# Sixteen sink columns turned ahead of the 128-column blocks of a group instead of behind them

## The chip, the core and the metric

The kernel runs on one core of a Trainium2 chip. The metric is the device time of one execution in microseconds (us). The core has five engines that run side by side and meet at semaphores: TensorE (PE; its weight loads are shown apart as PEld), VectorE (DVE), ScalarE (ACT), GpSimd (POOL) and SyncE (SP), which issues most of the DMAs. A matmul on PE is a pair: a weight load of the stationary operand (128 partitions by up to 128 columns), then a matmul that streams the moving operand past it. A *turn* is a transpose made with a matmul: the block to be turned is the stationary operand, an identity matrix the moving one.

## The reference

Three parts follow each other. The attention is the one that matters here: 2 batches, 8 heads, 768 positions, 64 dimensions a head; a query sees the last 128 positions and the first 4 ("sinks").

```python
scores = scale * np.matmul(q, k.transpose(0, 1, 3, 2))
keep = (pos[None, :] < 4) | ((rel >= 0) & (rel < 128))     # rel = query - key
a = softmax(np.where(keep, scores, -1e9))
attn = np.matmul(a, v)
...
theta = x @ w_theta;  y = w_tok_r . (x cos theta) + w_tok_i . (x sin theta)
u = x + y;  x2 = u + relu(u @ w_ch)
h = relu(x2 @ w_in);  g, v = halves of h;  v = w_spatial . norm(v) + b;  out = (g * v) @ w_out
```

## The kernel before

**The attention's tiles.** Two heads make a pair; each of 2 batches has 4 pairs, each of 6 tiles of 128 queries, 48 tiles m in all. Two tiles are a *group* g (24 groups: m = 2g and 2g + 1), two groups a *unit*. A tile's window of 128 positions reaches over two blocks of keys; the two triangles of scores that are seen complement one another, and DVE folds them into one 128-wide block of probabilities (`maxima`). For each head there are thus 128 folded columns and 4 sink columns. The probabilities of a group lie in one tile `probs[:, buffer, columns, head]`: 128 of the even tile, then 2 x 4 sink columns of both tiles side by side, then 128 of the odd tile, with the head as the innermost index. So a 128-column block of one head is read with a stride of two elements, the 16 sink values (2 tiles x 4 columns x 2 heads) without a gap.

**What PE does in a group.** `scores(m)` (L1204): three products of 64-row halves for each head. `times_v` (L1232): the products with v for the two tiles of two groups back, 64-column weight loads, two heads side by side. `turn_probs(m)` (L1214): two turns of 128 columns, one a head, into `pt_ps[m % 2]`; for the odd tile one more turn (L1216) of the 16 sink columns of both tiles, into columns 256 to 384 of `pt_ps[1]`. Then, in even groups, `turn_o` (L1252, four turns of a unit's output), in odd groups from 5 on `turn_x` (L1259, four turns of the normalised output).

**Who waits for whom.** The last matmul of `turn_probs` raises `s_pt`. DVE waits for it in `diagonal` (L903, it cuts the folded block to one triangle), ACT in `copy_pt` (L595, it copies the turned block out of PSUM; for the odd tile the sinks with it) and raises `s_ptc`, for which `times_v` waits. `s_exp` counts the exponentials (ACT, L576), two a tile. `scores(m)` waits until the exponentials of tile m - 2 are done, `turn_x` for DVE's normalising (L942), which in groups with g % 6 = 5 stands ahead of DVE's maxima and in the other odd groups behind them. POOL prepares the next pair's q and k (last step L464), of which `scores` waits for the fifth step.

**The order on PE** is written out by hand: the first tiles singly, from group 3 on by `group(g)`. Group g makes the scores of its tiles, multiplies v of group g - 2 and turns the probabilities of group g - 1. Behind the last group the theta products (L1181 to L1183) follow, and from there PE works through the later stages. Engines work their queues in order; semaphore waits stand in front of the first instruction that needs them.

Of the kernel before, what the change touches and what calls it, by code (L numbers as in the profile page):

```python
# [14 lines left out]
P = 128  # L15
# [20 lines left out]
SINKS = 4  # L36
WIN = 2 * P
# [3 lines left out]
FOLD = P + SINKS  # L41
# [14 lines left out]
def attn_moe_gmlp(nc, q_t, k_t, v_p, v_s, n_sink, window, w_theta, w_tok, w_ch, w_in, w_sp, b_spatial, w_out, out):  # L56
    ctx = ExitStack()
    with ctx:
        def sem(name):
            return ctx.enter_context(nc.semaphore(name))  # L60

        def at(name, offset, shape, dt):
            return nc.alloc_sbuf_tensor_at(name, shape, dt, offset=offset)
# [52 lines left out]
        probs = at("probs", o + 6144, [P, 2, 2 * FOLD, 2], F32)  # L116
# [88 lines left out]
        ident = at("ident", const_at, [P, P], F32)  # L205
# [19 lines left out]
        pt_ps = [banks[2][:, b, :] for b in range(2)]  # L225
# [23 lines left out]
        s_exp = sem("exp_done")  # L249
        s_pt = sem("pt_written")  # L250
        s_ptc = sem("pt_copied")
# [316 lines left out]
        def _(act):  # L568
# [41 lines left out]
            def total(u):  # L610

                _, row = place(u)
                act.wait_ge(s_exp, 2 * UNIT * (u + 1))
                if u >= 1:
                    act.wait_ge(s_rden, u)
                act.activation(den[:, :, :], sums[:, row:row + UNIT, :], ACT.Copy, bias=DEN_EPS).then_inc(s_den, 1)
# [218 lines left out]
        def _(dve):  # L835
# [233 lines left out]
            def add_y(turn):  # L1069
                _, b, n = z_of(turn)  # L1070
                dve.wait_ge(s_zused, turn + 1)
                part = (slice(None), slice(n, n + 1), slice(b * SEQ, (b + 1) * SEQ))
                dve.tensor_tensor(x_t[part].rearrange("p o (h t) -> p (o h) t", h=2),  # L1073
                                  banks[(turn + 1) % 2][:, :, 0:HALFSEQ],
                                  x_t[part].rearrange("p o (h t) -> p (o h) t", h=2), ALU.add).then_inc(s_u, 1)
# [102 lines left out]
        def _(pe):  # L1178
# [6 lines left out]
            def scores(m):  # L1185

                pair_no, i = divmod(m, TILES)
                b = pair_no % 2
                if pair_no == 0:
                    pe.wait_ge(s_first_lo, 2 if i < 2 else 3)  # L1190
                    if i >= 2:
                        pe.wait_ge(s_first_k, 1)
                else:
                    pe.wait_ge(s_split, 5 * pair_no)
                if m >= 2:
                    pe.wait_ge(s_exp, 2 * m - 2)
                last_tile = max(i - 1, 0) * STEP
                at_odd = SINKS * (m % 2)
                keys = slice(last_tile, last_tile + (FOLD + P if i else P))
                tile = slice(i * P, (i + 1) * P)  # L1200
                for part, (q_part, k_part) in enumerate(((q_lo[b], k_hi[b]), (q_hi[b], k_lo[b]), (q_hi[b], k_hi[b]))):
                    for h in range(2):
                        rows = slice(h * HD, (h + 1) * HD)
                        mm = pe.matmul(s_ps[m % 2][:, h, at_odd:at_odd + keys.stop - keys.start], q_part[rows, tile], k_part[rows, keys],  # L1204
                                       start=(part == 0), stop=(part == 2))
                        if part == 2:
                            mm.then_inc(s_sc, 1)

            def turn_probs(m):
                if m >= 2:  # L1210
                    pe.wait_ge(s_ptc, m - 1)
                for h in range(2):
                    pe.wait_ge(s_exp, 2 * m + h + 1)
                    mm = pe.transpose(pt_ps[m % 2][:, h * P:(h + 1) * P], probs[:, m // 2 % 2, (FOLD + SINKS) * (m % 2):(FOLD + SINKS) * (m % 2) + P, h], ident[:, :])  # L1214
                if m % 2:
                    mm = pe.transpose(pt_ps[1][0:4 * SINKS, WIN:WIN + P],  # L1216
                                      probs[:, m // 2 % 2, P:FOLD + SINKS, :].rearrange("p s h -> p (s h)"), ident[:, :])
                mm.then_inc(s_pt, 1)

            def times_v(first):  # L1220

                no, i = divmod(first, TILES)
                n, b = divmod(no, 2)
                pe.wait_ge(s_v[b], 32 * (n + 1))
                if first >= UNIT:
                    pe.wait_ge(s_oc, first // UNIT)

                def part(m, values, turned, start, stop):
                    cols = slice(m % UNIT * P, m % UNIT * P + P)
                    for h in range(2):  # L1230
                        rows = slice(h * HD, (h + 1) * HD)
                        mm = pe.matmul(o_ps[rows, cols], values[:, rows], turned[h], start=start, stop=stop)  # L1232
                    return mm

                for j in range(2):
                    m = first + j
                    pe.wait_ge(s_ptc, m + 1)
                    mm = part(m, v_raw[b][:, max(i + j - 1, 0), :], [p_t[j][:, h * P:(h + 1) * P] for h in range(2)], True,
                              i + j == 0)
                    if i + j:  # L1240
                        pe.wait_ge(s_vd, no + 1)
                        part(m, v_d[b][:, i + j - 1, :], [p_d[j][:, h, :] for h in range(2)], False, False)
                        pe.wait_ge(s_ptc, first + 2)
                        mm = part(m, v_sink[b][:, j, :], [p_t[1][:, WIN:WIN + P]] * 2, False, True)
                    mm.then_inc(s_pv, 1)

            def turn_o(u):
                pe.wait_ge(s_oc, u + 1)
                if u >= 1:
                    pe.wait_ge(s_xt, u)  # L1250
                for j in range(UNIT):
                    mm = pe.transpose(tr_ps[:, j * P:(j + 1) * P], x_raw[u % 2][:, j, :], ident[:, :])  # L1252
                mm.then_inc(s_to, 1)

            def turn_x(u):
                n, row = place(u)
                pe.wait_ge(s_norm, u + 1)
                for j in range(UNIT):
                    mm = pe.transpose(tr_ps[:, j * P:(j + 1) * P], x_sb[:, row + j, n * P:(n + 1) * P], ident[:, :])  # L1259
                mm.then_inc(s_tr, 1)  # L1260

            def x_times_theta(t, blocks=range(KC)):
                for c in blocks:
                    mm = product(theta_ps(t), xth[x_set(t)][:, c, :], xtl[x_set(t)][:, c, :], th_hi[:, c, :],
                                 th_lo[:, c, :], c == 0, c == KC - 1)
                return mm
# [5 lines left out]
            def group(g):  # L1272

                if g < GROUPS:
                    for m in (2 * g, 2 * g + 1):
                        scores(m)
                times_v(2 * g - 4)
                for m in (2 * g - 2, 2 * g - 1):
                    turn_probs(m)
                if g % 2 == 0 and g >= 4:  # L1280
                    turn_o((g - 4) // 2)
                if g % 2 == 1 and g >= 5:
                    turn_x((g - 5) // 2)
# [3 lines left out]
            scores(0)  # L1287
            scores(1)
            turn_probs(0)
            scores(2)  # L1290
            turn_probs(1)
            scores(3)
            scores(4)
            times_v(0)
            scores(5)
            turn_probs(2)
            turn_probs(3)
            for g in range(3, GROUPS - 2):
                group(g)
            pe.wait_ge(s_general, 2)  # L1300
            by_general = pe.value_load(general[0:1, 0:1])
            for g in range(GROUPS - 2, GROUPS + 1):
                group(g)
# [14 lines left out]
            with pe.If(by_general > 0):  # L1318
                with pe.Fori(0, PAIRS) as n:
                    for b in range(2):  # L1320
                        m = (2 * n + b) * TILES
                        pe.wait_ge(s_g_load, 64 * (2 * n + b) + 64)
                        pe.wait_ge(s_g_q, 2 * n + b + 1)
                        for i in range(TILES):
                            for h in range(2):
# [6 lines left out]
                                for g in range(2):  # L1332
                                    mm = pe.matmul(banks[0][:, g, 0:HALFSEQ], g_q_t[rows, i * P:(i + 1) * P],
                                                   g_k_t[rows, g * HALFSEQ:(g + 1) * HALFSEQ], start=True, stop=True)
                                mm.then_inc(s_g_sc, 1)
                                pe.wait_ge(s_g_exp, u + 1)
                                for t in range(TILES):
                                    mm = pe.transpose(banks[2][:, t // 3, t % 3 * P:(t % 3 + 1) * P],
                                                      g_probs[:, t * P:(t + 1) * P], ident[:, :])
                                mm.then_inc(s_g_pt, 1)  # L1340
                                pe.wait_ge(s_g_ptc, u + 1)
                                for t in range(TILES):
                                    mm = pe.matmul(o_ps[:, 0:HD], g_p_t[:, t, :], g_v_raw[:, t, rows], start=(t == 0),
                                                   stop=(t == TILES - 1))
# [4 lines left out]
                for j in range(4):  # L1349
                    mm = x_times_theta(j)  # L1350
# [140 lines left out]
```

## Time and profile before

| | us |
|---|---|
| median of 3 runs (417.38 to 420.62) | 417.47 |
| profiled execution | 417.22 |
| its span, first to last instruction | 415.4 |
| PE busy | 402.7 |
| DVE busy | 213.4 |
| POOL busy | 188.0 |
| ACT busy | 172.3 |

The span is what the views of the trace show; 1.8 us lie around it. Times in the views count from the span's start. The attention takes up about the first 95 us. The granted clock of PE is 1.0 of full speed over the whole span.

### The profile page before, as it was taken

The page shows a single profiled execution, that of the slowest core. Times are in us where ns is not written, and L with a number is a line of the kernel's source. Part 1 is how long each engine was busy: PE and PEld are TensorE (multiplying, and loading weights), DVE is VectorE, ACT ScalarE, POOL GpSimd, SP SyncE. Part 2 cuts the span into 40 slices and gives each one's busy share as a digit, 9 for nine tenths or more (in the row PEclk, how much of TensorE's full clock was granted, in tenths as well). Part 3 has the DMA queues.
Part 4 walks back from the last instruction along what each step waited for, and adds up shares of the span by engine and source line. Part 5 has one row for each costly group of instructions (what it writes and reads, how often), then busy time and mean ns, then how long its engine had stood idle before and what let it go on. Part 6 is the DMA issues. An engine that isn't in the chain of part 4 may idle for free.

```text
span 415.4 us, 6857 instructions
## 1 busy us (share of the span) xinstructions
PE 402.7 (97%) x2600; PEld 358.3 (86%) x2600; DVE 213.4 (51%) x433; ACT 172.3 (41%) x440; POOL 188.0 (45%) x135
## 2 busy tenths in 40 slices
PE   3999999999899999999999999999999999999996
PEld 2788888887688999999999888888888899999885
DVE  6678777766779954223227474165064022323221
ACT  4687878785675353223220153152233310101220
POOL 4958888985004779686442000000000565433442
PEclk9999999999999999999999999999999999999999
DMA  7668564100001200130000610000021000000222
GB/s 255 229 214 297 192 211 138 52 2 2 8 0 24 80 0 2 55 149 0 2 0 2 227 41 1 0 2 0 0 53 48 0 2 0 0 0 13 90 101 101
DMA packets 9987, 26.89 MB, mean 65 GB/s; under 512 B 1248, under 2 KB 2528, under 8 KB 9952
## 3 DMA queue, kind: packets, MB, share of 16 engines
q1 hardware_dynamic: 8592, 22.24, 15.3%
q0 software_dynamic: 1072, 4.19, 3.0%
q8 instruction: 21, 0.34, 0.3%
q14 instruction: 14, 0.11, 0.1%
q10 hardware_dynamic: 288, 0.00, 0.0%
HBM read 23.28 MB, written 3.15 MB: 64 GB/s over the span
## 4 chain that ended last, share of the span: by engine, by line
PE 94%; DVE 2%; ACT 1%; DMA 1%; issue 1%; SPq 0%; DVEq 0%
PE ps L1181 25%; PE ps L1183 25%; PE ps L1182 25%; PE ps L1232 7%; PE ps L1204 5%; PE ps L1214 3%; PE ps L1259 1%; PE ps L1252 1%; DMA k_raw<-in_k_t 1%; PE ps L1216 1%; ACT probs L576 0%; DVE ps L891 0%; DVE neg_max L896 0%; DVE q_lo L853 0%; DVE p_d L903 0%
## 5 line engine op out<-in xcount | busy, mean ns | idle before, releaser
L1181 PE MATMUL ps<-tok_hi,zl 128*128 128x384 f32 x192 | 64.2, 334 | 0.0
L1183 PE MATMUL ps<-tok_hi,zh 128*128 128x384 f32 x192 | 64.1, 334 | 0.0
L1182 PE MATMUL ps<-tok_lo,zh 128*128 128x384 f32 x192 | 64.1, 334 | 0.0
L576 ACT ACTIVATE probs<-ps,neg_max 128x132 f32<-128x132 f32 (+1 forms) x96 | 35.6, 387 | 15.7 <-DVE neg_max L896 14.7
L1073 DVE TENSOR_TENSOR x_t<-ps,x_t 128x768 f32<-128x768 f32 x16 | 15.3, 956 | 51.1 <-PE ps L1183 51.0
L548 POOL DMA_DIRECT2D wo_raw<-in_moe_w_out x1 | 0.8, 791 | 85.2 <-PE ps L1183 85.2
L1181 PEld LDWEIGHTS ps<-tok_hi,zl 128*128 128x128 f32 x192 | 36.0, 188 | 0.3 <-issue 0.2
L1182 PEld LDWEIGHTS ps<-tok_lo,zh 128*128 128x128 f32 x192 | 36.0, 188 | 0.0
L1183 PEld LDWEIGHTS ps<-tok_hi,zh 128*128 128x128 f32 x192 | 36.0, 188 | 0.0
L543 POOL TENSOR_TENSOR vl<-vn_sb,vh 128x768 fp32r<-128x768 f32 x8 | 19.6, 2449 | 35.8 <-ACT vh L773 35.8
L1183 PE MATMUL ps<-sp_hi,vh 128*128 128x384 f32 x96 | 32.1, 334 | 0.0
L1181 PE MATMUL ps<-sp_hi,vl 128*128 128x384 f32 x96 | 32.1, 334 | 0.0
L1182 PE MATMUL ps<-sp_lo,vh 128*128 128x384 f32 x96 | 32.1, 334 | 0.0
L516 POOL TENSOR_TENSOR zl<-cos_sb,zh 128x768 fp32r<-128x768 f32 x8 | 17.1, 2139 | 29.4 <-ACT zh L724 29.3
L516 POOL TENSOR_TENSOR zl<-sin_sb,zh 128x768 fp32r<-128x768 f32 x8 | 20.8, 2605 | 20.6 <-ACT zh L724 20.6
L1159 DVE TENSOR_TENSOR mixed<-ps,b_row 128x768 f32<-128x768 f32 x8 | 7.7, 958 | 42.2 <-PE ps L1183 42.2
L563 POOL TENSOR_TENSOR gl<-gate_t,gh 128x512 fp32r<-128x512 f32 x12 | 15.4, 1285 | 22.8 <-ACT gh L822 22.8
L896 DVE TENSOR_REDUCE neg_max<-ps 128x1 f32<-128x132 f32 (+1 forms) x96 | 23.8, 289 | 1.7
L781 ACT ACTIVATE x2h<-x 128x512 fp32r<-128x512 f32 x12 | 7.6, 632 | 39.5 <-DVE x L1096 39.5
L1204 PE MATMUL ps<-k_hi,q_lo 64*128 64x260 f32 (+1 forms) x96 | 17.3, 355 | 6.4 <-DVE k_lo L860 6.1
L471 POOL TENSOR_TENSOR tok_lo<-tok_raw,tok_hi 128x768 fp32r<-128x768 f32 x12 | 23.0, 1916 | 1.0
L724 ACT ACTIVATE zh<-sin_sb 128x768 fp32r<-128x768 f32 x8 | 6.8, 847 | 35.0 <-PE ps L1183 35.0
(144 smaller groups left out, 1099.8 us busy)
## 6 DMA issues: line engine op xcount, KB each, us to landing
tok_raw<-in_w_tok SPq DMA_DIRECT2D x6, 768.0 KB, 6.6
v_raw<-in_v_p SPq DMA_DIRECT2D x8, 384.0 KB, 3.1
out<-o_sb SPq DMA_DIRECT2D x12, 256.0 KB, 2.0
k_raw<-in_k_t SPq DMA_DIRECT2D x7, 394.0 KB, 5.1
q_raw<-in_q_t SPq DMA_DIRECT2D x7, 384.0 KB, 3.4
sp_raw<-in_w_sp SPq DMA_DIRECT2D x3, 768.0 KB, 6.2
in_raw<-in_moe_w_in POOLq DMA_DIRECT2D x1, 2048.0 KB, 8.0
v_sink<-in_v_s SPq DMA_DIRECT2D x8, 128.0 KB, 3.1
```

The source lines that it names most:

```text
L471: pool.tensor_tensor(tok_lo[:, tile, :], tok_raw[:, tile, :], tok_hi[:, tile, :].bitcast(F32), ALU.subtract).then_inc(s_wlo, 1)
L516: pool.tensor_tensor(zl[turn % 2][:, :, :], trig[c][:, b * TILES:(b + 1) * TILES, n * P:(n + 1) * P], zh[turn % 2][:, :, :].bitcast(F32), ...
L543: pool.tensor_tensor(vl[b][:, :, :], vn_sb[:, b * TILES:(b + 1) * TILES, bass.ds(n * P, P)], vh[b][:, :, :].bitcast(F32), ALU.subtract).th ...
L563: pool.tensor_tensor(gl[b][:, :, :], gate_t[:, :, bass.ds((2 * n + b) * P, P)], gh[b][:, :, :].bitcast(F32), ALU.subtract).then_inc(s_gl[b ...
L576: act.activation(probs[:, m // 2 % 2, cols, h], s_ps[m % 2][:, h, cols], ACT.Exp, bias=neg_max[:, m % 2, h:h + 1], accum_out=sums[:, m % G ...
L896: dve.tensor_reduce(neg_max[:, m % 2, h:h + 1], s_ps[m % 2][:, h, cols], AX.X, ALU.max, negate=True).then_inc(s_max, 1)
L1073: dve.tensor_tensor(x_t[part].rearrange("p o (h t) -> p (o h) t", h=2), banks[(turn + 1) % 2][:, :, 0:HALFSEQ], x_t[part].rearrange("p o ( ...
L1181: pe.matmul(dst, w_lo, m_hi, start=first, stop=False)
L1182: pe.matmul(dst, w_hi, m_lo, start=False, stop=False)
L1183: return pe.matmul(dst, w_hi, m_hi, start=False, stop=last)
L1204: mm = pe.matmul(s_ps[m % 2][:, h, at_odd:at_odd + keys.stop - keys.start], q_part[rows, tile], k_part[rows, keys], start=(part == 0), sto ...
L1232: mm = pe.matmul(o_ps[rows, cols], values[:, rows], turned[h], start=start, stop=stop)
```

## The change

The turn of the 16 sink columns becomes a function of its own, `turn_sinks(m)` (m the even tile of the group), and is called ahead of `turn_probs(m)` of the even tile in every group. It waits for the exponentials of both tiles (`s_exp` at 2m + 4) and for the copy of the odd tile before it (`s_ptc` at m). The signal `s_pt` of the odd tile is now raised by its second 128-column turn. At the start, where the two tiles of the first group are turned apart, it stands between scores(2) and turn_probs(1). The number of instructions on PE that compute is the same; the other engines' code is unchanged.

```diff
+            def turn_sinks(m):
+
+                if m:
+                    pe.wait_ge(s_ptc, m)
+                pe.wait_ge(s_exp, 2 * m + 4)
+                pe.transpose(pt_ps[1][0:4 * SINKS, WIN:WIN + P],
+                             probs[:, m // 2 % 2, P:FOLD + SINKS, :].rearrange("p s h -> p (s h)"), ident[:, :])
+
             def turn_probs(m):
                 if m >= 2:
                     pe.wait_ge(s_ptc, m - 1)
                 for h in range(2):
                     pe.wait_ge(s_exp, 2 * m + h + 1)
...
-                if m % 2:
-                    mm = pe.transpose(pt_ps[1][0:4 * SINKS, WIN:WIN + P],
-                                      probs[:, m // 2 % 2, P:FOLD + SINKS, :].rearrange("p s h -> p (s h)"), ident[:, :])
                 mm.then_inc(s_pt, 1)
...
                 times_v(2 * g - 4)
+                turn_sinks(2 * g - 2)
                 for m in (2 * g - 2, 2 * g - 1):
                     turn_probs(m)
...
             turn_probs(0)
             scores(2)
+            turn_sinks(0)
             turn_probs(1)
             scores(3)
             scores(4)
             times_v(0)
             scores(5)
+            turn_sinks(2)
             turn_probs(2)
             turn_probs(3)
```

In the changed file the lines have moved: the sink turn is L1214 there, the 128-column turns L1222, the products with v L1238, `turn_o` L1258, `turn_x` L1265.

PE's instructions at the end of an even group before the change. In each row stand the line, the output and inputs (the numbers tell buffers apart), columns of the weights by columns streamed, and the semaphores waited for (`exp_done` is s_exp, `pt_copied` s_ptc, `o_copied` s_oc):

```order
L1232 MATMUL ps<-p_t_87,v_sink_98 64x128
L1214 MATMUL ps<-ident,probs 128x128 [waits exp_done,pt_copied]
L1214 MATMUL ps<-ident,probs 128x128 [waits exp_done]
L1214 MATMUL ps<-ident,probs 128x128 [waits exp_done,pt_copied]
L1214 MATMUL ps<-ident,probs 128x128 [waits exp_done]
L1216 MATMUL ps<-ident,probs 16x128
L1252 MATMUL ps<-ident,x_raw_79 128x128 [waits o_copied]
```

And the same place after the change:

```order
L1238 MATMUL ps<-p_t_87,v_sink_98 64x128
L1214 MATMUL ps<-ident,probs 16x128 [waits exp_done,pt_copied]
L1222 MATMUL ps<-ident,probs 128x128 [waits exp_done,pt_copied]
L1222 MATMUL ps<-ident,probs 128x128 [waits exp_done]
L1222 MATMUL ps<-ident,probs 128x128 [waits exp_done,pt_copied]
L1222 MATMUL ps<-ident,probs 128x128 [waits exp_done]
L1258 MATMUL ps<-ident,x_raw_79 128x128 [waits o_copied]
```

The 16-column turn has moved from behind the four wide ones to the place right after the products with v, and has waits of its own.

PE at the start, around tile 1, as the difference of the two programs:

```order
 L1204 MATMUL ps<-k_hi_104,q_hi_100 128x260 x2
-L1214 MATMUL ps<-ident,probs 128x128 [waits exp_done] x2
-L1216 MATMUL ps<-ident,probs 16x128
+L1214 MATMUL ps<-ident,probs 16x128 [waits exp_done]
+L1222 MATMUL ps<-ident,probs 128x128 [waits exp_done] x2
 L1204 MATMUL ps<-k_hi_104,q_lo_102 128x260 [waits exp_done,first_keys_other_rests,first_pair_rests]
```

Here each wide turn waited for the exponential of its own head; now the sink turn, which waits for both, stands ahead of them.

## Rows read from the trace of the kernel before

**Rows 1.** The page: the chain that ended last, shares of the span.
```profile
PE 94%; DVE 2%; ACT 1%; DMA 1%; issue 1%; SPq 0%; DVEq 0%
```
**Rows 2.** Who waited for whom, PE, 0 to 95 us: total, times, longest.
```profile
PE ps L1232 <- ACT p_t L595: 0.3, 1, 0.3
```
**Rows 3.** Timeline of PE, end of an even group: start us, duration us.
```profile
43.52 0.39 PE L1232 MATMUL ps<-p_t,v_sink 128*64 128x128 f32 x4
43.84 0.74 PE L1214 MATMUL ps<-ident,probs 128*128 128x128 f32 x4
44.42 0.27 PE L1216 MATMUL ps<-ident,probs 128*16 128x128 f32 x1
44.53 0.60 PE L1252 MATMUL ps<-ident,x_raw 128*128 128x128 f32 x4
```
**Rows 4.** Timeline of the weight loads there; in brackets idle time before.
```profile
43.84 0.55 PEld L1214 LDWEIGHTS ps<-ident,probs 128*128 128x128 f32 x4 [0.17 <-issue]
44.30 0.10 PEld L1216 LDWEIGHTS ps<-ident,probs 128*16 128x16 f32 x1
```
**Rows 5.** First instructions of L1232 (at 42.4 us) and L1214 (43.8): ns min/median/max.
```profile
L1232 PEld LDWEIGHTS ps<-p_t,v_raw x2: 133/133/133, 42.4 to 42.4; 128*64 128x64 f32 x2
L1232 PE MATMUL ps<-p_t,v_raw x2: 323/323/323, 42.4 to 42.4; 128*64 128x128 f32 x2
L1214 PEld LDWEIGHTS ps<-ident,probs x1: 195/195/195, 43.8 to 43.8; 128*128 128x128 f32 x1
L1214 PE MATMUL ps<-ident,probs x1: 385/385/385, 43.8 to 43.8; 128*128 128x128 f32 x1
```
**Rows 6.** L1216 over the whole span, and that group's four of L1214, ns.
```profile
L1216 PEld LDWEIGHTS ps<-ident,probs x24: 91/102/112, 10.7 to 92.7; 128*16 128x16 f32 x24
L1216 PE MATMUL ps<-ident,probs x24: 272/273/421, 10.9 to 92.8; 128*16 128x128 f32 x24
L1214 PE MATMUL ps<-ident,probs x4: 281/283/385, 43.8 to 44.3; 128*128 128x128 f32 x4
```
**Rows 7.** Timeline of DVE in that group.
```profile
44.73 0.42 DVE L903 TENSOR_TENSOR p_d<-ps,tri_c 128x256 f32<-128x256 f32 x1 [0.75 <-PE ps L1216]
```
**Rows 8.** Timeline of all engines, an odd group with g = 7.
```profile
31.54 0.43 DVE L891 COPY_PREDICATED ps<-tri_r,ps 128x256 f32<-128x256 int32 x1 [0.60 <-PE ps L1204]
...
34.02 0.42 PEld L1259 LDWEIGHTS ps<-ident,x_sb 128*128 128x128 f32 x4 [0.23 <-DVE x_sb L942]
```
**Rows 9.** Timeline of PE, from scores to products with v, groups 11 and 12.
```profile
45.77 0.28 PE L1204 MATMUL ps<-k_hi,q_hi 64*128 64x260 f32 x2
45.98 0.66 PE L1232 MATMUL ps<-p_t,v_raw 128*64 128x128 f32 x8
...
48.90 0.28 PE L1204 MATMUL ps<-k_hi,q_hi 64*128 64x260 f32 x2
49.22 0.44 PE L1232 MATMUL ps<-p_t,v_raw 128*64 128x128 f32 x4
```
**Rows 10.** The chain that ended last, 83 to 100 us: start, us, what.
```profile
86.89 0.42 DVE p_d L903
...
93.87 0.47 PE ps L1181
```
**Rows 11.** Timeline of all engines at the start.
```profile
10.25 0.84 PE L1214 MATMUL ps<-ident,probs 128*128 128x128 f32 x2
10.60 0.20 PEld L1214 LDWEIGHTS ps<-ident,probs 128*128 128x128 f32 x1 [0.16 <-ACT probs L576]
...
11.23 0.59 PE L1204 MATMUL ps<-k_hi,q_lo 64*128 64x260 f32 x2
...
17.62 0.38 PE L1204 MATMUL ps<-k_hi,q_lo 64*128 64x260 f32 x2 [0.32 <-ACT probs L576]
```
**Rows 12.** Timeline of all engines around the first scores of the last pair.
```profile
77.58 1.82 POOL L464 TENSOR_TENSOR q_lo<-q_raw,q_hi 128x768 fp32r<-128x768 f32 x1
...
79.87 0.33 PE L1204 MATMUL ps<-k_hi,q_lo 64*128 64x128 f32 x2
```

More of the change, by code:

```diff
@@ L1213, in turn_probs @@
                     pe.wait_ge(s_exp, 2 * m + h + 1)
-                    mm = pe.transpose(pt_ps[m % 2][:, h * P:(h + 1) * P], probs[:, m // 2 % 2, (FOLD + SINKS) * (m % 2):(FOLD + SINKS) * (m % 2) + P, h], ident[:, :])
-                if m % 2:
-                    mm = pe.transpose(pt_ps[1][0:4 * SINKS, WIN:WIN + P],
-                                      probs[:, m // 2 % 2, P:FOLD + SINKS, :].rearrange("p s h -> p (s h)"), ident[:, :])
+                    mm = pe.transpose(pt_ps[m % 2][:, h * P:(h + 1) * P],
+                                      probs[:, m // 2 % 2, (FOLD + SINKS) * (m % 2):(FOLD + SINKS) * (m % 2) + P, h], ident[:, :])
                 mm.then_inc(s_pt, 1)
```

## The prediction

> **What bounds the kernel now.** Three views, in this order. The page: TensorE (PE) is busy 402.7 of 415.4 us (the table above) and the chain that ended last is 94% PE [rows 1]. So whatever makes PE's own sequence shorter can shorten the kernel, if no wait eats it. Then who waits for whom: in the first 95 us PE's late waits are single ones of 0.3 us [rows 2], hence in the attention stage, where all of the change lies, PE runs against its own instruction order. But that view counts only moments in which PE is empty; a delayed start hidden under the tail of the previous matmul doesn't appear. For those I read the timeline, start by start.
>
> One group there [rows 3]: the last value products (L1232), four 128-column turns (L1214), the sink turn (L1216), then the four turns of a unit's output (L1252). From 43.84 to 44.53 is 0.69 us. The weight loads beside them [rows 4] show where this time is lost: before the first L1214 load the load unit sat idle 0.17 us, and that load starts together with its matmul, so nothing covers it. The sink load at 44.30 begins 0.12 us ahead of its matmul at 44.42, under the turn before it.
>
> **What an uncovered load costs.** A matmul whose load was covered takes 273 ns in the rows (L1216: 272 to 273 as median [rows 6]). The first L1214 matmul took 385: its load of 195 ns shows for 385 - 273 = 112 ns. The first value product took 323, its 64-column load 133: it shows for 50 ns [rows 5]. Both times the shown part is the load minus 83 ns. The sink load takes 102 ns (91 to 112) [rows 6], so uncovered it should show for 102 - 83 = 19 ns, between 8 and 29. No row has a 16-column load in that place, so this is an estimate from the two rows. The bounds: 0 at one end, the 50 ns of the 64-column load at the other; I take 19.
>
> The rule of the Trainium skill (TensorE: Matmul & The Clock Gate, section LDWEIGHTS, loading the stationary operand) is columns / 1.2 in ns: 107, 53 and 13 for 128, 64 and 16 columns. The first two agree with the 112 and 50 above. With 13 in place of 19 the forecast below would be 0.07 us lower, no more.
>
> **The sum for one group.** A matmul of 128 columns moves on after 109 ns (0.11 from the sink turn at 44.42 to the next at 44.53 [rows 3]). Where the load behind it is one of 128 columns out of probs, the slot is 10 ns longer: those turns read 283 instead of 273 [rows 6]. Probs is read there with a stride of two.
> - Before: 112 (first load) + 3 slots of 119 (ahead of the second, third and fourth turn) + 2 of 110 (ahead of the sink turn and of what follows) = 689 ns, which is the 0.69 us measured.
> - After: 19 (sink load) + 4 slots of 119 (now all four wide loads lie behind a running turn) + 1 of 110 = 605 ns.
>
> A gain of 84 ns in each group for PE's own order; with the bounds of the sink load 53 to 103. The gap of about 0.09 us between the last value product (43.52 us, four of them, the last at 43.64, done moving at 43.75) and the first load at 43.84 stays: it is ahead of whichever turn comes first. The added waits cost nothing in the steady groups: the sink turn's two conditions (both tiles' exponentials, the copy of the odd tile of the group before) are what the scores and the value products right ahead of it in PE's row already waited for. The extra semaphore instruction is issued while PE still works on the value products.
>
> What else moves by it: the even tile's turns end 19 + 119 + 119 instead of 112 + 119 after the start, 26 ns later; the odd tile's end 19 + 4 x 119 = 495 instead of 112 + 3 x 119 + 110 = 579, so 84 ns **earlier**, and DVE and ACT wait for this one in half of the groups (DVE's L903 idles 0.75 us on L1216 [rows 7]).
>
> **In which groups the gain survives.** There are 24 sink turns [rows 6]; the first two belong to the start, 22 follow in groups 3 to 24, which I sort by what stands behind the turns on PE.
> - Even groups 4 to 22 go on with L1252: 10 of them; group 3 goes straight on to scores. No start behind them is late. 11 groups x 84 ns = 0.92 us. Where DVE waits in these for the odd tile's signal, that is early by the same 84 ns.
> - Groups 7, 9, 13, 15, 19 and 21 go on with L1259, and DVE normalises behind its maxima. There the load of L1259 waits 0.23 us for L942, and DVE's chain to it began when scores came, 31.54, after a wait on PE [rows 8]. This way from scores to L1259 doesn't contain the turns: PE comes 84 ns earlier and waits 84 ns longer. Gain 0 for 6.
> - Groups 5, 11 and 17: there DVE normalises first and L1259 isn't late, but the next value products are: 0.32 us from the last score start to the first of them (48.90 to 49.22) where the group before has 0.21 (45.77 to 45.98) [rows 9]. They wait for ACT's copy, which stands behind exponentials whose maxima DVE could begin only after the odd tile's signal of the even group before. That signal's 84 ns is counted above; the group's own is lost. Gain 0 for 3.
> - Groups 23 and 24: from the signal of group 22 the chain runs through DVE and ACT (L903 at 86.89) to PE's first theta product at 93.87 [rows 10]. PE waits there anyway. Gain 0 for 2.
>
> **The start.** Tile 1's turn starts at 10.25 as soon as one exponential is there; the second load is released at 10.60 [rows 11]. Now the sink turn needs both exponentials and stands ahead of both, so the first wide turn can't slip in before 10.60. Before, 10.60 to 11.23 are 0.63 us for a wide load, a wide and the sink slot, each about 0.21, since PE's spacing here is twice that of later. After, they are the sink load, shown for some 30 ns, a sink slot and two wide ones: 0.66. Cost 0.03 us, up to 0.1. The second group's gain dies in the wait at 17.62, where scores stand idle 0.32 us for an exponential [rows 11].
>
> **Is there a floor on another engine?** GpSimd's split for the last pair ends at 77.58 + 1.82 = 79.40 us, PE uses it at 79.87 [rows 12]: 0.47 us of cover. The chain to it, of GpSimd's work and the loads between, starts at a load of v that PE's products of group 13 release, so it takes part in the gains up to there; the 4 gains between (groups 14 to 20) are 0.34 us. It just fits; had it not, some 0.1 us would be given back. Behind 93.87 us PE is the chain almost without a break, so what is won by then stays to the end.
>
> Sum: -0.92 + 0.03 = -0.89 us. The profiled execution took 417.22, giving 416.33; against the median of 417.47 that is **416.6 us**.
>
> **Rivals.**
> - *Nothing arrives* (417.2 to 417.7): the first load isn't really uncovered, or the time is given back in a wait not seen, as in the eleven lost groups. The skill speaks for it: by TensorE: Matmul & The Clock Gate, Step-by-step, the queue pulls weight loads ahead of running matmuls, so position shouldn't matter. Against it stand the 0.17 us of idle load unit and the 385 ns. Time: 417.5.
> - *All 22 groups gain*, if DVE and ACT also come earlier: 22 x 84 ns = 1.85 us, 415.6. Against it the four kinds of chain above; for it, that odd tiles' signals are earlier everywhere.
> **How the numbers follow.** Chances: forecast 68%, nothing arrives 16%, all groups 10%, slower by the gap 6%. The forecast's own range: 11 x 53 ns less 0.1 to 11 x 103 ns, 0.5 to 1.15 us, 416.3 to 417.0. The range of 8 in 10 takes in nothing-arrives and most of all-groups, and 0.3 us for run-to-run scatter: 415.7 to 417.8. A difference under 1% (4.2 us) is about what a measurement of this kernel can't tell from no change; none of the cases reaches it, so faster by over 1% gets 1%, slower 1%.
>
> **What the profile after would show.** The sink load starts at the point of the old first wide load and its matmul takes 273 + 19 = 292 ns, and all wide turns 283, none 385. From the sink's start to the next line's start 0.60 us, not 0.69. Even groups shorter by 0.08 us, groups 7, 9, 13 and so on with some 0.3 us of idle before L1259's load instead of 0.23. PE's first theta product about 0.9 us before 93.87, and the later stages shifted as a whole. I would be wrong if the first wide turn took over 300 ns (the gap repeats), if the sink matmul took near 385, or if groups that I call free showed new late starts.

## The result: faster by 2.7 us, three times the forecast

The changed kernel takes 414.57 us (median of 5 runs, 414.23 to 414.94) against 417.47 for the kernel before, measured beside it: a ratio of 0.9936, with an interval of 0.9915 to 0.9957. The profiled execution took 414.57 against 417.22, its span 412.7 us against 415.4. So the change is worth 2.65 us in the profiles and 2.9 in the medians; the forecast was 0.89, and its range ended at 415.7.

The page of the changed kernel has 23 instructions more than the 6857 of before: the new waits on PE. It also has one packet fewer in the queue that brings instructions, which is a trace of what follows; before, that row read 21 packets.
```profile
span 412.7 us, 6880 instructions
q8 instruction: 20, 0.33, 0.3%
```
**Where the time went.** The same event in both traces, us from the start of the span:

| event | before | after | difference |
|---|---|---|---|
| first products with v | 12.88 | 12.91 | +0.03 |
| first theta product (end of attention on PE) | 93.87 | 92.81 | -1.06 |
| first product of the token stage | 131.26 | 128.59 | -2.67 |
| start of the spatial stage | 329.26 | 326.59 | -2.67 |
| end | 415.36 | 412.69 | -2.67 |

There are two gains: 1.06 us in the attention stage, where the change is, and 1.61 us in the theta products, where it is not.

**The attention stage.** The same even group as in [rows 3], now PE's timeline. In this kernel L1238 are the value products, L1214 the sink turn, L1222 the wide turns, L1258 and L1265 the turns of a unit's output (L1252 and L1259 before).
```profile
43.16 0.39 PE L1238 MATMUL ps<-p_t,v_sink 128*64 128x128 f32 x4
43.48 0.28 PE L1214 MATMUL ps<-ident,probs 128*16 128x128 f32 x1
43.59 0.64 PE L1222 MATMUL ps<-ident,probs 128*128 128x128 f32 x4
44.07 0.60 PE L1258 MATMUL ps<-ident,x_raw 128*128 128x128 f32 x4
```
From the first turn to the next line it is 44.07 - 43.48 = 0.59 us where it was 0.69. The weight loads, as in [rows 4]: the same 0.17 us gap is ahead of the sink load, and the four wide loads follow under running turns.
```profile
43.48 0.09 PEld L1214 LDWEIGHTS ps<-ident,probs 128*16 128x16 f32 x1 [0.17 <-issue]
43.48 0.55 PEld L1222 LDWEIGHTS ps<-ident,probs 128*128 128x128 f32 x4
```
The durations over the whole span, as in [rows 6] (min/median/max in ns):
```profile
L1214 PEld LDWEIGHTS ps<-ident,probs x24: 86/87/89, 10.6 to 91.2; 128*16 128x16 f32 x24
L1214 PE MATMUL ps<-ident,probs x24: 276/277/381, 10.6 to 91.2; 128*16 128x128 f32 x24
L1222 PE MATMUL ps<-ident,probs x96: 280/283/488, 8.1 to 91.7; 128*128 128x128 f32 x96
```
The sink load shows for 277 - 273 = 4 ns. From group 3 on the wide turns take 280 to 284 ns, none 385; the long ones, up to 488, all lie in the first 17 us.

A group that was called lost, as in [rows 8]: DVE's chain again begins with a wait for scores, and L1265's load again waits 0.23 us for L942. That idle time of the load unit did not grow to 0.3, because the load ahead of it is now a wide one. PE itself stands still longer: from the last turn of probabilities to the next scores it takes 0.265 us more than in groups without the wait (7, 13, 19) and 0.210 more (9, 15, 21), where it was 0.162 and 0.113. The 0.1 us won by the turns is all lost there.
```profile
31.28 0.43 DVE L891 COPY_PREDICATED ps<-tri_r,ps 128x256 f32<-128x256 int32 x1 [0.51 <-PE ps L1204]
...
33.76 0.42 PEld L1265 LDWEIGHTS ps<-ident,x_sb 128*128 128x128 f32 x4 [0.23 <-DVE x_sb L942]
```
The second kind of lost group, behind group 5, PE's timeline: the last scores and the products with v.
```profile
27.59 0.28 PE L1204 MATMUL ps<-k_hi,q_hi 64*128 64x260 f32 x2
28.00 0.44 PE L1238 MATMUL ps<-p_t,v_raw 128*64 128x128 f32 x4
```
From the last row of scores to the products it is 0.41 us there and 0.42 behind group 17, where [rows 9] have 0.32. In group 11 the same 0.1 us is lost one tile earlier, inside the scores; from its products with v to the next it is 3.24 us in both kernels.

**The theta products.** There are 144 of them: 12 tiles of 12. PE makes 48 (four tiles) between its last value products and turns, then takes the branch over the code for the general case, then makes the other 96. PE's timeline of the kernel before; the first row is the first product behind the branch, and the stop is in the middle of that tile's 12 products, which have nothing between them that could wait:
```profile
107.89 0.39 PE L1181 MATMUL ps<-th_hi,xtl 128*128 128x512 f32 x1
...
109.03 0.39 PE L1183 MATMUL ps<-th_hi,xth 128*128 128x512 f32 x1
110.86 0.39 PE L1181 MATMUL ps<-th_hi,xtl 128*128 128x512 f32 x1 [1.45 <-issue]
```
The products follow each other by 0.23 us, here by 1.83: a stop of 1.60 us, six products behind the branch. The bracket names no semaphore, DMA or engine. The view of who waited for whom, 95 to 135 us, has it as a row of its own (total, times, longest):
```profile
PE ps L1181 <- issue: 1.4, 1, 1.4
```
The same two products after the change, where that view has no such row:
```profile
107.96 0.39 PE L1183 MATMUL ps<-th_hi,xth 128*128 128x512 f32 x1
108.19 0.39 PE L1181 MATMUL ps<-th_hi,xtl 128*128 128x512 f32 x1
```
All of this lies behind 95 us, and the prediction works with the waits up to 95 us only.

### The profile page after: what moved, and what is told of

Read it like the earlier page. It is cut to its first block, busy times and chain, and to the rows that moved or that the text cites. A ratio compares the mean times of both kernels' runs of the same rounds, so it can differ in the third digit from the quotient of the medians.

```text
span 412.7 us, 6880 instructions
## 1 busy us (share of the span) xinstructions
PE 400.9 (97%) x2600; PEld 357.2 (87%) x2600; DVE 214.9 (52%) x433; ACT 172.0 (42%) x440; POOL 187.5 (45%) x135
## 4 chain that ended last, share of the span: by engine, by line
PE 93%; DVE 3%; ACT 1%; DMA 1%; issue 1%; SPq 0%; DVEq 0%
PE ps L1181 25%; PE ps L1183 25%; PE ps L1182 25%; PE ps L1238 7%; PE ps L1204 5%; PE ps L1222 2%; PE ps L1265 2%; PE ps L1258 1%; PE ps L1214 1%; DVE neg_max L896 1%; DVE ps L891 1%; DMA k_raw<-in_k_t 1%; ACT probs L576 1%; DVE x_sb L942 0%; DVE q_lo L853 0%
## 5 line engine op out<-in xcount | busy, mean ns | idle before, releaser
L471 POOL TENSOR_TENSOR tok_lo<-tok_raw,tok_hi 128x768 fp32r<-128x768 f32 x12 | 22.1, 1844 | 1.0
```

Of the source, the lines that this page charges most:

```text
L471: pool.tensor_tensor(tok_lo[:, tile, :], tok_raw[:, tile, :], tok_hi[:, tile, :].bitcast(F32), ALU.subtract).then_inc(s_wlo, 1)
```

## The experiments

Two questions: is the attention gain really that of the uncovered load, in those 11 groups; and why did a stop in another stage vanish? The first runs separate the two things that the change does to PE's program: another order, and 23 more instructions.

**Theory A** of the stop: it hangs on where the instructions lie. PE's instructions come in by a DMA queue of their own, and the stop lies six products, a dozen instructions and a few waits, behind the branch over the code for the general case. 23 more instructions ahead of it shift everything behind. **Theory B**: it hangs on timing, what PE does at 92.8 instead of 93.9 us.

### The waits alone, in the old order
```diff
+            def sink_waits(m):
+                if m:
+                    pe.wait_ge(s_ptc, m)
+                pe.wait_ge(s_exp, 2 * m + 4)
...
                 times_v(2 * g - 4)
+                sink_waits(2 * g - 2)
...
             scores(5)
+            sink_waits(2)
```

> The order of the kernel before, with the two waits of the changed kernel ahead of the wide turns, in every group; PE has the same number of instructions ahead of its first branch as the changed kernel (965 against 942). The profiles of before and after differ by 1.06 us up to the first theta product (93.87 against 92.81) and by another 1.61 us in the theta stage, where PE of before stands still in the middle of one block from 109.03 to 110.86 us without a wait. Theory A (code position): the 23 added instructions move PE's code, and the stop behind the branch goes with them; this kernel then has its first theta product at 93.9 us as before, no stop near 109, and takes 415.8 us (1.6 less than before). Theory B (order: the stop comes from PE's timing against something else, or is chance): the stop is here as in before, 417.4 us. Theory C (the waits themselves cost): over 417.7 us and first theta product later than 93.9.

Measured: 415.54 us (11 runs) against 417.05 (29 runs), ratio 0.9953 (0.9932 to 0.9973). The chain has the first theta product where it was, and behind it there is no stop:
```profile
93.90 0.47 PE ps L1181
```
The first token product comes at 129.66 instead of 131.26: 1.60 us. So nothing but added wait instructions, which let nothing start earlier, takes the stop away.

### The new order without the added waits
The own waits of the sink turn stay in the first two groups and the last; elsewhere it relies on the waits ahead of it. PE then has 2 instructions more than before, not 23.
```diff
             def turn_sinks(m):
-                if m:
-                    pe.wait_ge(s_ptc, m)
-                pe.wait_ge(s_exp, 2 * m + 4)
+                if m < 4 or m >= ALL - 2:
+                    if m:
+                        pe.wait_ge(s_ptc, m)
+                    pe.wait_ge(s_exp, 2 * m + 4)
```

> The changed order, but the sink turn has waits of its own only in the first two groups and the last one, where nothing else on PE has waited for the same before; PE has 944 instructions ahead of its branch, 2 more than before. Theory A (code position): first theta product at 92.8 us as after the change, but the stop of 1.6 us near 108 us is back; 416.3 us. Theory B: no stop, 414.6 us.

Measured: 416.32 us (12 runs), ratio 0.9981 (0.9967 to 0.9996). First theta product at 92.88, so the attention gain is there. And the stop is back, one product earlier than before:
```profile
107.80 0.39 PE L1182 MATMUL ps<-th_lo,xth 128*128 128x512 f32 x1
109.61 0.39 PE L1183 MATMUL ps<-th_hi,xth 128*128 128x512 f32 x1 [1.42 <-issue]
```
One product is one weight load and one matmul: two instructions more ahead, and the stop is two instructions earlier. The two runs part the change cleanly: one has the 1.6 us alone, the other the 1.0 us alone.

### The sinks ahead in the groups called free, and in the others alone
Both have all the waits; `ahead(m)` decides where the turn itself stands.
```diff
+            def ahead(m):
+                g = m // 2 + 1
+                return g == 3 or g % 2 == 0 and 4 <= g <= 22
...
+                if ahead(m):
+                    sinks(m)
...
+                if m % 2 and not ahead(m - 1):
+                    mm = sinks(m - 1)
```

> The sink turn stands ahead only in group 3 and the even groups 4 to 22 (11 of 24), behind elsewhere; the waits stand ahead in all. The prediction holds that only these 11 gain: first theta product at 92.8 to 92.9 us, the same as with all groups, and about 414.6 us. If the other groups give something too, it is later than 92.9 by as much.

> The complement: the sink turn stands ahead in groups 1, 2, 5, 7, 9, 11, 13, 15, 17, 19, 21, 23 and 24 only. By the prediction nothing is won in any of them: first theta product at 93.9 us; with code position as in the changed kernel 415.8 us, with the stop 417.4. If each group won 0.1 us, the first theta product would be at 92.6.

Measured: the free groups alone 414.71 us (12 runs), ratio 0.9943 (0.9925 to 0.9962); the waiting ones alone 415.64 (7 runs), 0.9956 (0.9938 to 0.9973). Neither has the stop. The first theta products, one row of the chain of each:
```profile
93.02 0.47 PE ps L1181
```
```profile
93.89 0.47 PE ps L1181
```
With the free groups alone the start of this execution ran 0.24 us later; from the turns of group 3 to the first theta product it took 73.11 us, with the whole change 73.14. The other 13 groups together gave nothing (93.89 against 93.87). The sorting into 11 and 13 is confirmed.

### Instructions that are never executed
```diff
             with pe.If(by_general > 0):
+                for _ in range(32):
+                    pe.wait_ge(s_ident, 2)
```

> The kernel before with 16 wait instructions more in PE's part of the general case, which is skipped at run time: nothing that is executed changes, only what lies behind the branch moves by 16 instructions in the code. Theory A (code position): the stop of 1.6 us near 109 us is gone, first theta product at 93.9 us as before, 415.5 us as with the executed waits. Theory B (the 23 added waits act through PE's timing): stop stays, 417.1.

> As above with 6 instructions. The stop stood ahead of the 54th product matmul of the theta stage (index 54 of 144) with no added instructions and ahead of index 53 with 2; a matmul is a load and a product, two instructions. Theory A: the stop is here, 3 matmuls earlier than before, ahead of index 51, and as long, 1.8 us from start to start. Theory B: at the same matmul as before.

> The changed kernel with 233 skipped instructions more: with the 23 of the change 256, and 256 instructions of 64 bytes would be the 16 KB that one fetch in the page's queue 8 brings (0.34 MB in 21). Theory A: the code behind the branch lies towards these pieces as in the kernel before, and the stop is back ahead of index 54, about 1.6 us; first theta product at 92.8; 416.2 us. Theory B: as the changed kernel, 414.6.

Measured, **16 in the kernel before**: 415.55 us (5 runs) against 416.99 (17 runs), ratio 0.9962 (0.9949 to 0.9975), and no stop. The rows are the last product ahead of the branch and the first behind it; the 96 products behind it take 0.17 us more than in the changed kernel:
```profile
107.83 0.39 PE L1183 MATMUL ps<-th_hi,xth 128*128 128x512 f32 x1
108.09 0.47 PE L1181 MATMUL ps<-th_hi,xtl 128*128 128x512 f32 x1
```
**6 in the kernel before**, one execution: 420.63 us. The stop is there, three products earlier and longer, and the clock falls 0.5 us behind its end:
```profile
109.45 0.39 PE L1183 MATMUL ps<-th_hi,xth 128*128 128x512 f32 x1
111.95 0.40 PE L1181 MATMUL ps<-th_hi,xtl 128*128 128x512 f32 x1 [2.11 <-issue]
```
In the table by stretches (length; busy PE, weight loads, DVE, ACT, POOL; granted clock; DMA) the clock is 1.00 ahead of the stop and 0.50 from 112.8 to 115.5 us, where the products follow each other by 0.43 us; from 116 us on it is 1.00 again:
```profile
104.00:109.00 5.00, 5.00 (x23) 3.87 (x22) 4.66 (x10) 1.28 (x3) 0.00 (x0) 1.00 0.02 5
112.80:115.50 2.70, 2.70 (x8) 2.10 (x7) 2.70 (x6) 1.00 (x2) 0.00 (x0) 0.50 0.04 9
```
Of the 3.4 us by which this execution is longer than the profile of the kernel before, 0.9 lie ahead of theta, with 0.8 us of waits for GpSimd's L464, and 2.5 in the theta products.

**233 in the changed kernel**: 416.32 us (12 runs), ratio 0.9997 (0.9979 to 1.0015). The median is 0.7 us below that of the kernel before, but two executions of 418.88 and 419.61 us widen the interval, and the ratio alone shows no difference; the profile does. Theta begins at 92.22, not at the 92.8 expected: in this execution the first turn of a unit's output came at 22.78, in that of the changed kernel at 23.32, and from there to theta they took 69.45 and 69.49. The stop is back at the very product at which the kernel before had it, with the 21st packet:
```profile
107.38 0.39 PE L1183 MATMUL ps<-th_hi,xth 128*128 128x512 f32 x1
109.32 0.39 PE L1181 MATMUL ps<-th_hi,xtl 128*128 128x512 f32 x1 [1.55 <-issue]
```
```profile
q8 instruction: 21, 0.34, 0.4%
```
So the stop comes and goes with code that never runs, moves with it, and returns after 256 instructions. Theory A stands, B falls: theta begins 1.65 us apart in two kernels that both have it.

**Where the stop stands.** Counted from the branch, it comes ahead of the 7th product in the kernel before and with 256 instructions more, ahead of the 6th with 2 more, ahead of the 4th with 6 more: always the same place in the code. That place lies six products behind the branch in the kernel before, 12 instructions, and behind the waits that stand ahead of the tile, four in the program. An estimate from that is that 12 to 16 instructions more push it to the branch or ahead of it, into code that is skipped, and with 16, 23 and 71 more (the last in `sinks_twice` below) the stop is gone. The trace's packets of queue q8 fit. In every kernel a packet starts within 0.5 us of the first product behind the branch. In the four with the stop, PE goes on 1.3 to 1.5 us after that packet has ended (before: it lasts from 107.99 to 109.37, PE goes on at 110.86), and the next packet starts 3.8 to 4.6 us after the start of this one. In the eight without, it takes 18 us or more. That PE waits for this fetch is thus read from times, not shown by a run of its own. In the kernel before, PE has no other stop without a named cause over 0.1 us, though 21 packets come.

The Trainium skill (Runtime: NRT & Kernel Launch, Instruction fetch mechanics) describes it: code is fetched ahead in sequence, in blocks of 16 KiB or 256 instructions, and a taken branch to a place outside the fetched window has to wait for a fetch. The block of 256 agrees with the one run that adds 256. The place does not: here PE waits three to six products behind the branch's target, and not at it. No run here leaves the branch out, so its part is not shown, nor the exact number between 6 and 16 at which the stop vanishes.

### Can the groups with L1265 be won too?
In the changed kernel, DVE's normalising is put between its two maxima in groups 7, 9, 13, 15, 19 and 21.
```diff
-                for m in (2 * g, 2 * g + 1):
-                    maxima(m)
+                maxima(2 * g)
+                if g % 2 == 1 and g >= 5 and g % 6 != 5:
+                    normalise((g - 5) // 2)
+                maxima(2 * g + 1)
```

> The changed kernel, with DVE's normalising in groups 7, 9, 13, 15, 19 and 21 between the maxima of the two tiles instead of behind them. In the changed kernel PE's starts in these groups are 0.26 and 0.21 us later than the slot between the last wide turn and L1265. If only L942's place causes that, PE gains 3 x 0.26 + 3 x 0.21 = 1.4 us, 413.2 us. The rival: the odd tile's maxima, exponentials and copies come 0.6 us later and the next products with v wait for them instead; then nothing is won or it is slower, 414.6 to 416 us.

Measured: 414.50 us (6 runs), ratio 0.9947 (0.9930 to 0.9964): the same as the change, so it is the rival that holds and not the 413.2. L1265 now starts in its slot, and the wait has moved to the next products with v, 0.44 us behind the last scores:
```profile
32.52 0.64 PE L1222 MATMUL ps<-ident,probs 128*128 128x128 f32 x4
33.00 0.60 PE L1265 MATMUL ps<-ident,x_sb 128*128 128x128 f32 x4
...
34.26 0.30 PE L1204 MATMUL ps<-k_hi,q_hi 64*128 64x260 f32 x2
34.70 0.73 PE L1238 MATMUL ps<-p_t,v_raw 128*64 128x128 f32 x8
```
From the first turn of a unit's output to the first theta product it took 69.57 us against 69.49: nothing won.

### The sink turn in the middle, and twice
The uncovered load by itself. First the sink turn between the even and the odd tile's turns, with the same instructions as the change:
```diff
+                turn_probs(2 * g - 2)
                 turn_sinks(2 * g - 2)
-                for m in (2 * g - 2, 2 * g - 1):
-                    turn_probs(m)
+                turn_probs(2 * g - 1)
```

> The sink turn, with its waits, between the turns of the even and the odd tile: PE has the instructions of the changed kernel, in the same number. If the gain comes from which load stands behind the gap (195 ns wide or 102 ns narrow), it is gone: 0.69 us from the first wide load to the next line as before, first theta product at 93.9 us, 415.6 us. If it came from the odd tile's signal not being raised by the sink turn any more, it stays: 92.8 us and 414.6 us.

Measured: 415.69 us (10 runs) against 417.06 (19 runs), ratio 0.9979 (0.9964 to 0.9993). From the first turn to the next line 44.59 - 43.90 = 0.69 us, as before the change:
```profile
43.90 0.50 PE L1222 MATMUL ps<-ident,probs 128*128 128x128 f32 x2
44.24 0.27 PE L1214 MATMUL ps<-ident,probs 128*16 128x128 f32 x1
44.35 0.40 PE L1222 MATMUL ps<-ident,probs 128*128 128x128 f32 x2
44.59 0.60 PE L1258 MATMUL ps<-ident,x_raw 128*128 128x128 f32 x4
```
Then the sink turn ahead and once more behind the odd tile's:
```diff
+                if m % 2:
+                    mm = pe.transpose(pt_ps[1][0:4 * SINKS, WIN:WIN + P],
+                                      probs[:, m // 2 % 2, P:FOLD + SINKS, :].rearrange("p s h -> p (s h)"), ident[:, :])
```

> The sink turn is made twice, ahead of the wide turns and behind them, with the same result in the same place. In the rows of after the slots would add up to 4 + 4 x 119 + 110 + 109 = 699 ns for a group, against 689 with the one turn behind: a 25th of the price of a turn's slot, since the first one only fills the place of the wide load. First theta product at 94.0 us, 415.7 us. If a turn costs its slot of 0.11 us wherever it stands, 0.80 us a group, 95.1 us and 416.8 us.

Measured: 415.95 us (10 runs), ratio 0.9977 (0.9967 to 0.9988). The group takes 44.94 - 44.24 = 0.70 us: one sink turn more than before the change, for 0.01 us more. (In this execution the start ran 0.36 us later; from there to theta it took 70.45 us, before 70.39.)
```profile
44.24 0.28 PE L1214 MATMUL ps<-ident,probs 128*16 128x128 f32 x1
44.35 0.64 PE L1222 MATMUL ps<-ident,probs 128*128 128x128 f32 x4
44.83 0.27 PE L1225 MATMUL ps<-ident,probs 128*16 128x128 f32 x1
44.94 0.60 PE L1261 MATMUL ps<-ident,x_raw 128*128 128x128 f32 x4
```
An added turn of 0.11 us thus costs what the uncovered wide load did. The load that comes first behind the gap decides what the gap costs; the turns behind it cost their slots in either order.

The profiled execution of the middle order took 417.95 us, the longest of its ten, and has one wait more: PE stood for GpSimd's split of the last pair, which itself had waited 3.3 us for a load of k. So its first theta product comes at 96.10, which less the 2.13 us is 93.97, near the 93.9 expected.
```profile
82.10 0.33 PE L1204 MATMUL ps<-k_hi,q_lo 64*128 64x128 f32 x2 [2.13 <-POOL q_lo L464]
```
In the change this split ended 0.91 us ahead of its use (76.17 + 1.82 = 77.99, used at 78.90).

### The kernels side by side
Medians in us:

| | sinks behind | sinks ahead |
|---|---|---|
| with the stop | 417.05 | 416.32 (without the added waits), 416.32 (233 skipped) |
| without it | 415.54 (waits alone), 415.55 (16 skipped), 415.64 (waiting groups), 415.69 (in the middle) | 414.57 (the change), 414.71 (free groups), 414.50 (normalising between) |

Down a column the stop costs 1.4 to 1.8 us; along a row the order gives 0.7 to 1.2. The parts in the profiles, 1.61 and 1.06, lie within these. The medians are of several sessions, in which the kernel before had 416.99 to 417.47, so a tenth or two in them means nothing.

## Why the prediction was wrong

**What held.** The mechanism of the order, and where it counts:
- The sink load starts behind the gap, and the wide turns read 280 to 284 ns. The first turn no longer takes 385, and no second gap came, so the rival "slower, by a second gap" fell, as did "nothing arrives".
- 11 groups gain and 13 don't, shown by the two halves apart; "all 22 groups gain" fell. The places of the losses are the forecast ones, L942 and the products with v behind groups 5, 11 and 17. Group 11 alone loses it one step earlier.
- The first products with v came 0.03 us later, the forecast number, but this agreement may be luck: the first turn came 0.17 us earlier in that execution, and from it to the products it took 4.76 us instead of 4.56. That stretch scatters from 4.56 to 4.75 in the four profiles with the old start and from 4.55 to 4.84 in the six with the sink turn once, ahead, at tile 1, so a cost of 0.03 can't be told.
- The floor on GpSimd wasn't reached in the profile of the change: 0.91 us of cover. That it is near is shown by two other executions, in which PE waited for the last pair's L464: 0.55 us with 6 skipped instructions, 2.13 with the sinks in the middle.

**The mis-sized term.** The sink load shows for 4 ns, not 19. I took the uncovered load as 102 - 83; behind the gap it lasts 87, and 87 - 83 = 4. The 102 was read from loads that lie behind a wide one. That makes 99 ns for a group instead of 84, and 11 x 99 ns - 0.03 = 1.06 us instead of 0.89. By the rule of the Trainium skill (TensorE: Matmul & The Clock Gate, LDWEIGHTS (loading the stationary operand)), columns / 1.2, it would be 13, nearer than my 19 and still above the measured 4. But that rule is for the load's own duration, and I had set it beside the part that shows, 112 and 50; the loads themselves lasted 195, 133 and 87 ns, against 107, 53 and 13. With this term right, the forecast would have been 416.4 on my scale, inside the range.

**The step that failed** is the last one before the sum: "Behind 93.87 us PE is the chain almost without a break, so what is won by then stays to the end." What was won did stay. But "almost" hid a break of 1.60 us which the change removed, and the sum had no term for the change's effect on the code itself. Of the 23 added wait instructions I asked only what they cost while they run, and found nothing; that was right, and their length was not asked for. The stop stood in the trace of before, as 1.45 us of "issue" in the middle of a tile's products. It is also a part of the "issue 1%" in the shares of the chain [rows 1], which is 3.3 us in all; that share alone would not have told, as the changed kernel's page has the same 1%. The row of the stop was there to be read, but I worked with the waits up to 95 us, since all of the change lies there, and gave those behind no term.

With it, from the profiles: 417.22 - 1.06 - 1.61 = 414.55, measured 414.57. Before the runs, a rival "the added instructions move the stop, or end it" could have been named with its price, up to 1.6 us. The trace of before has the stop six products behind the branch, fewer instructions than the 23 added, which made that rival worth a chance; that they end it no row of the kernel before told.

## What to carry to other kernels

Where PE goes from one form of products to another, look whether the first weight load behind the change is uncovered; here, from the 64-column products with v to the turns, it was in every group, and the narrowest load in that place won 0.1 us. A stop of PE in the middle of products, with nothing named as its cause, was here a matter of where the code lies. Then any edit that adds or drops instructions ahead of it can move the time by more than what it is made for. Before such a change is judged, make the two kernels equally long: the kernel before, with the same number of instructions in skipped code ahead of that place, tells the change's own effect from that of its length.

## What was not expected of the hardware

- The stop of 1.6 us (2.3 in one execution: 111.95 - 109.45 less 0.23) goes with 16 skipped instructions, stays with 2 executed or 6 skipped ones, and is back after 256.
- In that one execution TensorE's granted clock fell to 0.50 behind the 2.1 us of "issue", the lower of its two levels (1.2 and 2.4 GHz), and was back at 1.00 at 116 us; behind the stops with 1.42 to 1.55 us of "issue" it stayed at 1.00. This comes from a single run.
- A weight load of 16 columns lasts 87 ns behind the gap and 102 ns behind a wide load.
